# First attention unit in two halves, and the order of the kernel's first products

## What was changed

Unit 0 is worked through in two halves of four heads each (`g` = 0 and 1), with score banks, transpose banks, value banks and semaphores of their own for the first half. The 10 warm-up matmuls become 7, and the fillers behind them become 9 and 2. The first v tile is cut into its eight products with the high weights, which come before the transposes of unit 1, and its four with the low weights, which come after the scores of unit 3; scores 2 and 3 and the values product of unit 1 lie between them. The v block of unit 0 is loaded ahead of the first two weight chunks, the low parts of weights are taken in another order, one of them on VectorE, and ScalarE rounds chunks 1 to 3 behind the exponential of unit 1. The diff, without the declarations of twelve new semaphores:

```diff
@@ -64,9 +64,12 @@
 
 
 QK_RING, V_RING, A_RING, M_RING = 2, 2, 2, 4
-WARM_UP, WARM_N = 10, 416
-FILL_FIRST, FILL_SCORES, FILL_TRANSPOSES, FILL_VALUES = 14, 8, 4, 6
-SCORES, SCORES_1, TRANSPOSED, VALUES, F_RING = 4, 2, 0, 6, 3
+WARM_UP, WARM_N = 7, 416
+FILL_FIRST, FILL_VALUES = 9, 2
+SCORES, TRANSPOSED, VALUES, F_RING = 4, 0, 6, 3
+
+
+HALF_SCORES, HALF_TRANSPOSED, HALF_VALUES = (4, 2), (0, 1), (6, 2)
 
 F_ORDER = (("v", 0), ("v", 1), ("v", 2), ("u", 0, 0), ("u", 0, 1), ("v", 3), ("u", 0, 2), ("v", 4),
            ("u", 0, 3), ("v", 5), ("u", 1, 0), ("v", 6), ("u", 1, 1), ("v", 7), ("u", 1, 2), ("v", 8),
@@ -87,7 +90,7 @@
 SPLIT_X = {2: (5,), 3: (7,), 5: (10,), 6: (12,)}
 SPLIT_AT = {j: i for at in (SPLIT_EXP, SPLIT_X) for i in at for j in at[i]}
 LO_AFTER = {i: SPLIT_X.get(i, ()) + SPLIT_EXP.get(i + 1, ()) for i in range(2, NU)}
-LO_AFTER.update({0: (0, 1), 1: (2, 3) + SPLIT_EXP[2]})
+LO_AFTER.update({1: (2, 3), 2: SPLIT_EXP[2] + SPLIT_X[2] + SPLIT_EXP[3]})
 N_RAW = C_SG + 3
 RAW_SLOT = [j if j < C_SG else C_SG + (j - C_SG) % (3 if j < C_O else 2) for j in range(N_CHUNK)]
 RAW_PREV = [max([k for k in range(j) if RAW_SLOT[k] == RAW_SLOT[j]], default=None) for j in range(N_CHUNK)]
@@ -97,7 +100,7 @@
 def load_order():
 
 
-    first = [("qk", 0), ("qk", 1), ("chunk", 0), ("chunk", 1), ("v", 0), ("chunk", 2), ("chunk", 3),
+    first = [("qk", 0), ("qk", 1), ("v", 0), ("chunk", 0), ("chunk", 1), ("chunk", 2), ("chunk", 3),
              ("qk", 2), ("v", 1), ("qk", 3), ("chunk", 4), ("chunk", 5)]
     events = []
     for p in range(NU):
@@ -278,6 +281,18 @@
         summed = sem("summed")
         inverted = sem("inverted")
         normed = sem("normed")
...
         transposed = sem("transposed")
         at_copied = sem("at_copied")
         zeros_ok = sem("zeros_ok")
@@ -323,13 +338,26 @@
 
             return t[:, :, n * TQ:(n + 1) * TQ].rearrange("p (g r) t -> p g r t", g=2)
 
-        def scores_bank(n):
-            return SCORES_1 if n == 1 else SCORES
-
         def scores_at(n):
 
-            bank = scores_bank(n)
-            return psum[:, bank:bank + 2, 0:NP * KEYS].rearrange("p s (j k) -> p s j k", j=NP)
+            return psum[:, SCORES:SCORES + 2, 0:NP * KEYS].rearrange("p s (j k) -> p s j k", j=NP)
+
+        def half_scores_at(g):
+
+            bank, c0 = HALF_SCORES[g], 2 * g * KEYS
+            return psum[:, bank:bank + 2, c0:c0 + 2 * KEYS].rearrange("p s (j k) -> p s j k", j=2)
+
+        def half_values_at(g):
+
+            return psum[:, HALF_VALUES[g], :].rearrange("p (r g t) -> p g r t", r=2, g=2)[:, g]
+
+        def half_stat(t, g):
+
+            return t[:, 0, :].rearrange("p (s j) -> p s j", s=2)[:, :, 2 * g:2 * g + 2]
+
+        def half_wide(t, g):
+
+            return half_stat(t, g).rearrange("p s (j k) -> p s j k", k=1).broadcast_to([P, 2, 2, KEYS])
 
         def split_hi(eng, j):
 
@@ -419,16 +447,12 @@
                 kind, i = F_ORDER[f][:2]
                 if f >= F_RING:
                     pe.wait_ge(free_f, f - F_RING + 1)
-                elif f_bank(f) in (SCORES_1, SCORES_1 + 1):
-                    pe.wait_ge(shifted, 2)
+                else:
+                    pe.wait_ge(x_full, 1)
                 if kind == "v":
-
-                    def weights_ready(t):
-                        pe.wait_ge(w_lo, C_V + t + 1)
-
                     pe.wait_ge(x_lo, i + 1)
                     last = product(f_bank(f), P, HALF_FF, lambda h, t: x_r[:, h, t, i * P:(i + 1) * P],
-                                   lambda h, t: wv_r[:, h, t, :], KT, weights_ready if i == 0 else None)
+                                   lambda h, t: wv_r[:, h, t, :], KT)
                 else:
                     d = F_ORDER[f][2]
 
@@ -450,37 +474,63 @@
 
 
 
-            def scores(n):
-
-                s, bank = n % QK_RING, scores_bank(n)
-                if n == 2:
-                    pe.wait_ge(shifted, 1)
-                elif n > 2:
-                    pe.wait_ge(shifted, n)
-                if n == 0:
+            def first_v(lows):
+
+                for t in range(KT):
+                    if lows:
+                        pe.wait_ge(w_lo, C_V + t + 1)
+                    else:
+                        pe.wait_ge(w_hi, C_V + t + 1)
+                        if t < 2:
+                            pe.wait_ge(x_lo_a, 1)
+                        else:
+                            pe.wait_ge(x_lo, 1)
+                    for a in range(1 if lows else 2):
+                        last = nc.tensor.matmul(psum[:, f_bank(0), :], x_r[:, a, t, 0:P], wv_r[:, 1 if lows else 0, t, :],
+                                                start=(not lows and t == 0 and a == 0),
+                                                stop=(lows and t == KT - 1))
+                if lows:
+                    last.then_inc(tile_f, 1)
+
+            def pair_scores(s, p, bank):
+
+                at_q = p * (TQ + KEY_COLS)
+                for c in range(NC):
+                    at_k = at_q + TQ + KEY_AT[c]
+                    for e in range(2):
+                        rows = slice(D * e, D * e + D)
+                        last = nc.tensor.matmul(
+                            psum[CHUNK * c:CHUNK * c + CHUNK, bank + e, p * KEYS:(p + 1) * KEYS],
+                            qk_sb[rows, s, at_q + CHUNK * c:at_q + CHUNK * (c + 1)],
+                            qk_sb[rows, s, at_k:at_k + KEYS], start=True, stop=True)
+                return last
+
+            def half_scores(g):
+
+                if g == 0:
                     pe.wait_ge(qk_first, 16)
                 else:
-                    pe.wait_ge(qk_in[s], 16 * (n // QK_RING + 1))
+                    pe.wait_ge(qk_in[0], 16)
+                pair_scores(0, 2 * g, HALF_SCORES[g])
+                pair_scores(0, 2 * g + 1, HALF_SCORES[g]).then_inc(scored if g else scored_a, 1)
+
+            def scores(n):
+
+                s = n % QK_RING
+                if n == 1:
+                    pe.wait_ge(shifted_a, 1)
+                else:
+                    pe.wait_ge(shifted, n)
+                pe.wait_ge(qk_in[s], 16 * (n // QK_RING + 1))
                 for p in range(NP):
-                    if n == 0 and p == NP // 2:
-                        pe.wait_ge(qk_in[0], 16)
-                    at_q = p * (TQ + KEY_COLS)
-                    for c in range(NC):
-                        at_k = at_q + TQ + KEY_AT[c]
-                        for e in range(2):
-                            rows = slice(D * e, D * e + D)
-                            last = nc.tensor.matmul(
-                                psum[CHUNK * c:CHUNK * c + CHUNK, bank + e, p * KEYS:(p + 1) * KEYS],
-                                qk_sb[rows, s, at_q + CHUNK * c:at_q + CHUNK * (c + 1)],
-                                qk_sb[rows, s, at_k:at_k + KEYS], start=True, stop=True)
+                    last = pair_scores(s, p, SCORES)
                 last.then_inc(scored, 1)
 
             def transposes(n):
 
-                if n == 0:
-                    pe.wait_ge(ident_ok, 2)
-                if n >= 1:
-                    pe.wait_ge(at_copied, 2 * n)
+                pe.wait_ge(at_copied, 2 * n)
+                if n == 1:
+                    pe.wait_ge(at_copied_a, 2)
                 for e in range(2):
                     pe.wait_ge(normed, 2 * n + e + 1)
                     for g in range(2):
@@ -489,46 +539,74 @@
                                                    p_sb[:, n % A_RING, e, 2 * g * KEYS:2 * (g + 1) * KEYS], ident[:, :])
                     last.then_inc(transposed, 1)
 
+            def half_transposes(g):
+
+                if g == 0:
+                    pe.wait_ge(ident_ok, 2)
+                else:
+                    pe.wait_ge(shifted, 1)
+                pe.wait_ge(normed, g + 1)
+                for e in range(2):
+                    last = nc.tensor.transpose(psum[:, HALF_TRANSPOSED[g], (2 * e + g) * TQ:(2 * e + g + 1) * TQ],
+                                               p_sb[:, 0, e, 2 * g * KEYS:2 * (g + 1) * KEYS], ident[:, :])
+                last.then_inc(transposed, 1)
+
+            def values(n, g, bank):
+
+                s = n % V_RING
+                for c in range(NC):
+                    for e in range(2):
+                        out = psum[D * e:D * e + D, bank, :].rearrange("p (r t) -> p r t", r=2)
+                        last = nc.tensor.matmul(
+                            out[:, :, g * TQ + CHUNK * c:g * TQ + CHUNK * (c + 1)],
+                            v_sb[:, s, c, e, g, :], at_sb[n % 2][:, 2 * e + g, c, :, :],
+                            start=True, stop=True)
+                return last
+
+            def half_attend(g):
+
+                if g == 0:
+                    pe.wait_ge(v_in[0], 16)
+                    pe.wait_ge(at_copied_a, 2)
+                else:
+                    pe.wait_ge(at_copied, 2)
+                values(0, g, HALF_VALUES[g]).then_inc(attended if g else attended_a, 1)
+
```

(183 more changed lines are left out.)

## What the kernel has to compute

```python
# 1. chunked attention: 2 batches, 8 heads, 768 tokens, head size 64
for each chunk of 32 queries:
    keys = 8 memory keys + tokens from 16 before to 8 after the chunk
    a = exp(s - max(s)), s = scale * q_c @ keys.T
    out = (a / (sum(a) + 1e-09)) @ values
x = out as (2, 768, 512)
# 2. gated layer: h = gelu(x @ w_in); u, v = halves of h
v_n = layer norm of v over its 512 columns, times g_ln
v_s = w_sg @ v_n + b_sg          # over the 768 tokens
x = x + (u * v_s) @ w_out
# 3. conv layer: h = relu(x @ w_in2); c = 3-tap convolution of h over tokens
out = (h * sigmoid(c)) @ w_out2
```

## The kernel as it stood

| what | value |
|---|---|
| time, median of 3 (lowest to highest) | 329.25 us (329.17 to 329.51) |
| the profiled execution's own time | 329.49 us |
| its span in the profile | 327.3 us |
| TensorE matmul busy | 322.2 us (98%) |
| VectorE, ScalarE, GpSimd busy | 174.4, 146.0, 114.5 us |
| TensorE's share of the chain that ended last | 96% |

### Profiler output for the unedited kernel

How to read it: one execution, slowest core, us unless ns; L and a number is a source line. 1 busy time by engine, 2 the same in 40 slices (tenths; PEclk the granted TensorE clock), 3 DMA queues, 4 the chain that set the end, 5 groups by cost and what they waited for, 6 DMA issues and landing times.

```text
span 327.3 us, 6556 instructions
## 1 busy us (share of the span) xinstructions
PE 322.2 (98%) x2754; PEld 294.4 (90%) x2754; DVE 174.4 (53%) x266; ACT 146.0 (45%) x250; POOL 114.5 (35%) x132
## 2 busy tenths in 40 slices
PE   8999999999999999999999999999999999999996
PEld 4677888888889999999999999999999988888886
DVE  1555455554298489965434335899999970000000
ACT  2666554555677560000022226988888841010101
POOL 3666452223189887743388770000000000000000
PEclk9999999999999999999999999999999999999999
DMA  7986566452040002110013221111110002010101
GB/s 275 409 323 249 191 234 216 156 184 86 3 114 0 2 0 60 39 33 2 0 32 98 64 65 20 34 46 32 32 35 0 0 8 91 32 66 32 64 32 67
DMA packets 11262, 28.04 MB, mean 86 GB/s; under 512 B 1504, under 2 KB 1760, under 8 KB 11232
## 3 DMA queue, kind: packets, MB, share of 16 engines
q1 hardware_dynamic: 11232, 27.61, 24.6%
HBM read 24.46 MB, written 3.15 MB: 84 GB/s over the span
## 4 chain that ended last, share of the span: by engine, by line
PE 96%; POOL 1%; issue 1%; ACT 1%; DVE 0%; POOLq 0%; ACTq 0%
PE psum L412 85%; PE psum L503 4%; PE psum L472 3%; PE psum L488 2%; PE psum L512 2%; PE psum L448 1%; POOL wu_r L356 1%; DVE x_r L654 0%; DVE x_r L652 0%; POOL p_sb L977 0%; ACT wu_r L345 0%; ACT at_sb L775 0%; POOL warm L957 0%; ACT ob L943 0%; ACT x_f L782 0%
## 5 line engine op out<-in xcount | busy, mean ns | idle before, releaser
L412 PE MATMUL psum<-y_r,i_hi 128*128 128x384 f32 x256 | 64.9, 334 | 0.0
L412 PE MATMUL psum<-sg_r,vn_r 128*128 128x384 f32 x288 | 50.1, 334 | 0.0
L412 PEld LDWEIGHTS psum<-sg_r,vn_r 128*128 128x128 f32 x288 | 49.9, 188 | 0.0
L412 PEld LDWEIGHTS psum<-y_r,i_hi 128*128 128x128 f32 x256 | 46.2, 188 | 0.0
L412 PE MATMUL psum<-y_r,i_lo 128*128 128x384 f32 x128 | 42.8, 334 | 0.0
L892 ACT ACTIVATE y_r<-yw 128x384 fp32r<-128x384 f32 x16 | 8.4, 526 | 62.4 <-DVE yw L717 62.4
L412 PE MATMUL psum<-x_r,wu_r 128*128 128x384 f32 x192 | 35.9, 339 | 0.0
L412 PE MATMUL psum<-wv_r,x_r 128*128 128x512 f32 x144 | 35.3, 394 | 0.1
L412 PE MATMUL psum<-gated_r,wo_r 128*128 128x384 f32 x192 | 33.4, 334 | 0.0
L412 PEld LDWEIGHTS psum<-gated_r,wo_r 128*128 128x128 f32 x192 | 33.3, 188 | 0.0
L412 PEld LDWEIGHTS psum<-x_r,wu_r 128*128 128x128 f32 x192 | 33.0, 188 | 0.2
(11 more groups left out here) (86 smaller groups left out, 538.0 us busy)
## 6 DMA issues: line engine op xcount, KB each, us to landing
raw<-weights SPq DMA_DIRECT2D x29, 256.0 KB, 2.6
qk_sb<-qk SPq DMA_DIRECT2D x11, 656.0 KB, 6.3
v_sb<-v_win SPq DMA_DIRECT2D x12, 512.0 KB, 4.4
result<-ob SPq DMA_DIRECT2D x11, 256.0 KB, 2.0
raw_e<-weights SPq DMA_DIRECT2D x8, 256.0 KB, 6.8
qk_sb<-qk SPq DMA_DIRECT2D x2, 328.0 KB, 3.1
b_bc<-b_sg SPq DMA_DIRECT2D x1, 384.0 KB, 4.2
result<-ob SPq DMA_DIRECT2D x2, 128.0 KB, 1.8
```

The costliest lines, as they stand in the source:

```text
L412: last = nc.tensor.matmul(psum[0:m, bank, 0:n], stat(a, t), mov(b, t), start=(t == 0 and i == 0), stop=(t == tiles - 1 and i == 2))
```

## Timing with the edit

The edit hardly moved the run time (+0.37%).

The changed kernel took 330.78 us (median of 20, 329.27 to 332.52) where the kernel before took 329.39 us (median of 20, 329.07 to 330.0): 1.39 us slower, a ratio of 1.0037 with a 95% interval of 1.0024 to 1.0049. The profiled execution took 330.98 us, with a span of 329.2 us (before 329.49 us, with a span of 327.3 us). So the span grew by 1.9 us and the time by 1.5 us: outside the span the changed kernel spent about 1.8 us in every execution, where the kernel before spent about 2.2 us. Why is not known.

The account below looks back on a forecast made before the run. TensorE was taken to bound the kernel. Removed warm-up matmuls (1.1 us) and fillers (4.1 us) gave a ceiling of 5.2 us; with gaps and waits, 2.1 us remained: 327.1 us, range 325.6 to 328.9.

Parts of the forecast that it names:

- a gain of 2.1 us: Pair of products at 28.21 us, third v tile and first u tile: to end near 31.0 instead of 33.07 us.
- What bounds the kernel: From about 28 us TensorE runs matmuls without a gap; bringing the u tile forward brings the end forward by as much.
- The half chain: Unit 0's normalisation, ended at 10.59 us before, to end at about 7.1 us (first half) and 8.4 us (second).
- only short waits left: After the first v tile's high products: short waits for copies and normalisation of units 1 to 3, 2 to 3 us in sum.
- The rival named: Fewer fillers, more gaps: TensorE falls to warm-up pace, some 4 us of work at half pace, about 330.5 us; slower 0.11.

## Looking back

### Why the prediction was wrong

The prediction was 327.1 us, a gain of 2.1 us; the kernel took 330.78 us and was 1.39 us slower than before.

**What bounds the kernel: right.** It said that every microsecond won at the first u tile (a tile of layer 2's first products, which ended at 33.07 us) would be won at the end. That tile ended 1.88 us later, and the span was 1.9 us longer.

**The half chain: right in the main.** It put the normalisations of the two halves of unit 0 at 7.1 and 8.4 us; they ended at 7.46 and 8.89 us. A half took more than half the time: its maximum took VectorE 0.42 us, where the whole unit's took 0.69 us. It put the high products of the first v tile at 10.5 to 13.8 us; they ran from 11.75 to 14.8 us, and so ended 1.0 us late. The chain that ended last goes back from there to the scores of unit 1, which waited for their data until 8.38 us.

**The step that failed: "a gain of 2.1 us" with only short waits left.** The sum counted waits for data and busy engines, and took it for granted that TensorE always has its next instruction. It did not. The main cause of the slower time is that TensorE ran dry of instructions for 2.52 us, from 18.40 to 20.92 us, in the middle of the scores of unit 3. The change put the transposes of unit 1, two runs of scores and a values product one behind the other. From its 449th to its 705th recorded instruction TensorE took 5.3 us before (15.13 to 20.47 us), and 2.9 us after (15.29 to 18.19 us). The next 256 instructions, in one transfer of 16 KB on TensorE's instruction queue (a refill), were loaded from 18.51 to 19.59 us, after it had stopped; before, they had been loaded by 18.18 us, 2.3 us ahead of need. The changed kernel with half of the scores of unit 2 left out, 64 instructions and 0.43 us less, did not stop there and took 327.93 us, 0.9954 of the time before. With eight fillers more, 1.58 us of useless work ahead of the stop, it stopped at the same 705th instruction, which was now an earlier score, and took 329.78 us, less than without them. With 64 small matmuls added far earlier, the stop moved from the scores of unit 3 into the values product of unit 1, again to the 705th instruction, a second one came at the 449th, and the time was 330.8 us.

The Trainium skill, page "Runtime: NRT & Kernel Launch", section "Instruction fetch mechanics", says that an engine's instructions are refilled in blocks of 16 KiB, 256 instructions, by a DMA queue of its own, and that the cost of crossing a block is mostly hidden. The trace agrees on the blocks, with stops 256 instructions apart. On the cost it agrees for the kernel before, where no such stop is seen at the same places, and not for the changed kernel, where one crossing cost 2.52 us.

**The rival named: half right.** The prediction's way to slower was that with fewer fillers and more gaps the clock falls, to about 330.5 us. That lies near the 330.78 us measured, in part by luck. The clock did fall, in 13 of 20 executions, which took about 1.5 us longer than the others (medians 331.19 and 329.64 us); how long TensorE was dry in those others is not known. In the profile the four low products, the four transposes and the second v tile took 1.63, 1.06 and 3.84 us; with eight more fillers, at full clock, they took 1.20, 0.60 and 3.00 us, 1.73 us less together. But in the profile the fall came behind the 2.52 us in which TensorE was dry, and not behind the gaps of the first unit: from 6 to 20 us the granted clock was 1.00. With the stall shortened by the fillers, the clock stayed at 0.999 or more in all ten executions. And the clock is not the whole loss: at full clock the changed kernel still took 329.64 us, where before took 329.39 us.

**The size of the gain: also too large.** With no stall and the full clock, the changed kernel without half of the scores of unit 2 had the u tile ready 1.13 us earlier than before (31.94 us) and took 1.54 us less (327.93 against 329.47 us). Up to 0.43 us of either is the work left out. So, by estimate, 0.7 to 1.5 us of the 2.1 us forecast are left when the stall is away: GpSimd's low parts of weights and the normalisation of unit 3 (ready at 26.57 us) then set the pace, which the forecast had counted as a short wait.

**What stays open.** Why a refill comes so late. The one of the stop started 3.2 us after TensorE had begun the block before, at its 449th instruction (18.51 against 15.29 us); in the kernel before the change it was 1.9 us. The traces speak for the loads that share the DMA engines. Without 1 MB of loads the delay was 0.8 us at that block, in a stretch with 73 GB/s, and 6.5 us at the next, with 312 GB/s. In the changed kernel itself, the refills behind the 1217th and 1473rd instruction, with under 20 GB/s, started 0.4 and 0.2 us after them; the one behind the 1729th, with 286 GB/s, 5.3 us after. But the rate alone doesn't set the delay: at 404 GB/s each, it was 1.9 us before the change and 3.2 us after. That the refill stands behind the loads is likely and was not shown. Putting the first v tile whole at its old place, behind the halves, didn't help to tell: it took 330.47 us, because the scores of unit 2 then waited for their data until 13.54 us and the clock fell.

### What to carry to other kernels

Count the instructions of a stage, not only its time. Here 64 scores are 128 TensorE instructions in 0.86 us, the twelve products of a v tile are 24 in 3.0 us, and an order that puts the dense runs side by side can outrun the instruction stream while the DMA engines are full of loads. The sign of it in a trace is an idle time of the "issue" kind in the middle of a run of equal instructions, with a transfer on the engine's instruction queue that ends shortly before the run goes on (1.3 us here). The kernel before had a whole v tile between its short runs, and its refill was 2.3 us ahead of need. And a stall of TensorE is paid twice if the clock falls behind it: here 2.52 us, and 1.73 us more in the three groups of products that followed.

### What the runs showed of the hardware that was not expected

TensorE's instruction stream came in blocks of 256 instructions; each refill took 0.9 to 1.2 us in the stops above, and TensorE went on 1.3 to 1.6 us after its end. These refills started 1.9 to 6.5 us after TensorE had begun the block before in stretches in which the DMA queues moved 312 to 410 GB/s, and 0.8 us after it in one with 73 GB/s. And 1.58 us of fillers put in ahead of a stop cost less than nothing: the kernel with them was 1.0 us faster than without, as the stop shrank from 2.52 to 0.61 us and the clock held, though a second stop of 1.16 us came behind it.
